# Asking for the first two weight slabs two tiles later, with their splits moved to the last tiles and the tail

### Which function is being tuned?

```python
for t in range(S):
    state = gamma[None, :, None, None] * state + np.einsum('bhd,bhe->bhde', k[:, :, t], v[:, :, t])
    y[:, :, t] = scale * np.einsum('bhd,bhde->bhe', q[:, :, t], state)
x = y.transpose(0, 2, 1, 3).reshape(B * S, H * D)
...
logits = x @ w_gate
expert_idx = np.argmax(logits, axis=1)
h = np.maximum(np.einsum('ecd,edf->ecf', disp, w1), 0.0)
y = np.einsum('ecf,efd->ecd', h, w2)
...
h = np.maximum(x @ w_in, 0.0)
return (h * h @ w_out).astype(np.float32)
```

### What was edited?

The two early slabs are asked for at tiles t = 7 and 9 in place of 5 and 7. ScalarE's four half copies move from t = 7, 8, 10, 11 to t = 9, 10, 11 and behind the last tile's row copy; VectorE makes one quarter split at t = 10, and the others behind the loop, three of them about the last tile's `choose` and four after the first block's input is split. TensorE's wait for the first slab's split and the two unread products behind it are dropped in front of the last routing; sixteen small unread products are put behind the first tile's scores. SyncE sends the rows of the last two tiles to `x_all` after the first block's gather has landed, with slab 2 asked for between them. Before it asks for slab 1 of the second block, it waits until that block's gather has landed.

```diff
@@ -383,7 +383,7 @@
                 if t + 3 < NT:
                     sp.wait_ge(scores_ready, t + 1)
                     load_kq(t + 3)
-                if t:
+                if t and t < NT - 1:
                     send_rows(t - 1)
                 if t + 3 < NT:
                     if chunk(t) < C - 1:
@@ -391,10 +391,11 @@
                     else:
                         sp.wait_ge(y_ready, t + 1)
                     load_kv(t + 3)
-            send_rows(NT - 1)
             for r in range(2):
                 sp.wait_ge(slots_landed[r], 16)
+            send_rows(NT - 2)
             load_slab(2)
+            send_rows(NT - 1)
             load_slab(3)
 
             def load_next(row, slab, i):
@@ -402,6 +403,10 @@
                     sp.dma_start(row_next[:, r:r + 1], slot_token[ds(row + r * P, P), :]).then_inc(row_next_landed, 16)
                 for j in range(RING):
                     sp.wait_ge(split_done, RING * i + j + 1)
+                    if isinstance(i, int) and j == 1:
+
+                        for r in range(2):
+                            sp.wait_ge(slots_landed[r], 32)
                     sp.dma_start(stage[:, j, :], slabs[ds((slab + j) * P, P), :]).then_inc(slab_landed[j], 16)
 
 
@@ -576,6 +581,11 @@
             def clear(lo, hi):
                 nc.scalar.memzero(y_sorted[:, lo * BANK:hi * BANK]).then_inc(y_cleared, 1)
 
+            def first_half(n):
+                j, half = n // 2, slice(n % 2 * SLAB // 2, (n % 2 + 1) * SLAB // 2)
+                act.wait_ge(slab_landed[j], 16)
+                nc.scalar.activation(w_hi[:, j, half], stage[:, j, half], ACT.Copy).then_inc(first_hi, 1)
+
             clear(14, 16)
             act.wait_ge(ones_ready, 1)
             nc.scalar.activation(parts[:, 0:1], ones[:, 0:1], ACT.Copy)
@@ -585,23 +595,22 @@
             for t in range(NT):
                 if chunk(t):
                     copy_state(t)
-                if t in (5, 7):
-                    load_slab((5, 7).index(t))
+                if t in (7, 9):
+                    load_slab((7, 9).index(t))
                 if t:
                     copy_rows(t - 1)
                 if t and t + 1 < NT and chunk(t + 1):
                     scale_q(t + 1)
-                if t in (7, 8, 10, 11):
-
-                    n = (7, 8, 10, 11).index(t)
-                    j, half = n // 2, slice(n % 2 * SLAB // 2, (n % 2 + 1) * SLAB // 2)
-                    act.wait_ge(slab_landed[j], 16)
-                    nc.scalar.activation(w_hi[:, j, half], stage[:, j, half], ACT.Copy).then_inc(first_hi, 1)
+                if t in (9, 10, 11):
+
+                    n = (9, 10, 11).index(t)
+                    first_half(n)
 
                 if t >= NT - 2:
                     act.wait_ge(v_scaled, NT - 2)
                     clear(2 * (t - NT + 2), 2 * (t - NT + 2) + 2)
             copy_rows(NT - 1)
+            first_half(3)
             clear(4, 8)
             act.wait_ge(y_ready, NT)
             act.wait_ge(state_ready, to_state(NT - 1))
@@ -830,15 +839,16 @@
                     nc.vector.tensor_copy(row_block[:, :], first_sum[:, :]).then_inc(row_first_ready, 1)
                 if t:
                     choose(t - 1)
-                if t in (8, 9, 10):
-                    split_first(t - 8)
+                if t == 10:
+                    split_first(0)
                 keep_y(t)
                 if t:
                     rank_tile(t - 1)
                     hot_slots(t - 1)
+            split_first(1)
+            split_first(2)
+            choose(NT - 1)
             split_first(3)
-            choose(NT - 1)
-            split_first(4)
             rank_tile(NT - 1)
 
 
@@ -864,7 +874,7 @@
                 dve.wait_ge(xt_hi_done, b + 1)
                 nc.vector.tensor_tensor(x_lo[:, 2 * b:2 * b + 2, 0:BLOCK], ps_late[:, b],
                                         x_hi[:, 2 * b:2 * b + 2, 0:BLOCK].bitcast(F32), ALU.subtract).then_inc(xt_split, 1)
-            for n in (5, 6, 7):
+            for n in (4, 5, 6, 7):
                 split_first(n)
 
             def plan_blocks():
@@ -1139,10 +1149,15 @@
 
 
             pe.wait_ge(ones_ready, 1)
-            for _ in range(32):
-                nc.tensor.matmul(ps[:, 4, 0:P], ones[:, :], ones[:, :], start=True, stop=True)
+            def unread(n):
+                for _ in range(n):
+                    nc.tensor.matmul(ps[:, 4, 0:P], ones[:, :], ones[:, :], start=True, stop=True)
+
+            unread(32)
             for t in range(NT):
                 scores(t)
+                if t == 0:
+                    unread(16)
                 if t == NT - 1:
                     first_rows(t - 2).then_inc(first_ready, 1)
                 elif t >= 2:
@@ -1157,12 +1172,6 @@
                     rank_rows(t - 1)
                 if chunk(t) < C - 1:
                     add_state(t)
-            def spin(n):
-
-                for _ in range(n):
-                    nc.tensor.matmul(ps[:, 4, :], w_hi[:, 0, 0:P], w_hi[:, 0, 0:BANK], start=True, stop=True)
-
-            pe.wait_ge(split_done, 1)
             def late_rows(t):
 
                 j = t - NT + LATE
@@ -1184,7 +1193,6 @@
                     nc.tensor.matmul(ps_late[:, k // 2, k % 2, r * P:r * P + m], slot_rows[0:m, r, k * P:(k + 1) * P],
                                      ident[0:m, 0:m], start=False, stop=False, skip_group_check=True)
 
-            spin(2)
             route(NT - 1)
             logits(NT - 1)
             late_rows(NT - 2)
```

### Where does the old version spend its time?

The page is one execution under the profiler, slowest core; times in us unless marked ns, Lnnn a source line. Parts: engine busy times, 40 slices in busy tenths (PEclk is TensorE's granted clock), DMA queues, the critical chain, the costliest instruction groups (busy, mean ns, idle before and its releaser), DMA issues.

```text
span 523.2 us, 8826 instructions
## 1 busy us (share of the span) xinstructions
PE 499.4 (95%) x3135; PEld 436.2 (83%) x3135; DVE 280.0 (54%) x522; ACT 267.2 (51%) x428; POOL 138.8 (27%) x123
## 2 busy tenths in 40 slices
PE   6999989799999999999999999999999999999993
PEld 6887868698999999999888888888888888888882
DVE  2676757868788688778562233444333236342111
ACT  3536757456767767577553443454433337333211
POOL 1433441011110110680142221352212235122212
PEclk8999989799999999999999999999999999999997
DMA  8999747555575674775652222226223223100002
GB/s 284 276 249 317 225 93 315 206 216 192 206 270 173 268 249 158 244 239 154 233 192 105 106 81 80 100 70 231 80 80 120 96 105 107 53 0 0 0 0 80
DMA packets 21750, 81.80 MB, mean 156 GB/s; under 512 B 7776, under 2 KB 8032, under 8 KB 14560
## 3 DMA queue, kind: packets, MB, share of 16 engines
q1 hardware_dynamic: 17408, 72.64, 40.8%
q0 software_dynamic: 4032, 6.78, 4.1%
q10 hardware_dynamic: 288, 2.10, 1.3%
HBM read 75.13 MB, written 6.36 MB: 156 GB/s over the span
## 4 chain that ended last, share of the span: by engine, by line
PE 79%; DMA 9%; DVE 3%; ACT 3%; issue 2%; POOL 1%; SPq 0%; POOLq 0%; DVEq 0%; ACTq 0%
PE ps L324 49%; PE ps L344 16%; PE ps L346 7%; DMA y_sorted<-tiles_in 6%; DMA slot_rows<-x_all,row_block 2%; PE ps L1083 1%; ACT w_hi L574 1%; PE ps L1066 1%; DMA slot_token<-token_i,slot_i 1%; PE ps L1074 1%; PE ps L1207 1%; DVE w_lo L752 1%; PE ps L1110 1%; PE ps L1093 1%; POOL out L531 1%
## 5 line engine op out<-in xcount | busy, mean ns | idle before, releaser
L324 PE MATMUL ps<-w_hi,h_split 128*128 128x512 f32 x384 | 125.1, 389 | 0.0
L752 DVE TENSOR_TENSOR w_lo<-stage,w_hi 128x2048 fp32r<-128x2048 f32 x46 | 104.7, 2288 | 33.8 <-ACT w_hi L574 33.8
L324 PE MATMUL ps<-x_split,w_hi 128*128 128x512 f32 x384 | 118.3, 389 | 0.7 <-DVE x_split L974 0.7
L526 POOL TENSOR_TENSOR square<-relu 128x512 f32<-128x512 f32 x48 | 64.1, 1336 | 190.3 <-ACT relu L719 190.0
L574 ACT ACTIVATE w_hi<-stage 128x2048 fp32r<-128x2048 f32 x54 | 102.2, 1907 | 11.8 <-PE ps L324 11.8
L1023 DVE TENSOR_TENSOR h_split<-square,h_split 128x512 fp32r<-128x512 f32 x48 | 33.2, 692 | 134.4 <-POOL square L526 134.4
L719 ACT ACTIVATE relu<-ps 128x512 f32<-128x512 f32 x48 | 28.6, 596 | 130.3 <-PE ps L324 130.3
L324 PEld LDWEIGHTS ps<-x_split,w_hi 128*128 128x128 f32 x384 | 72.0, 188 | 15.8 <-DVE x_split L974 1.0
L324 PEld LDWEIGHTS ps<-w_hi,h_split 128*128 128x128 f32 x384 | 72.1, 188 | 15.1
L344 PE MATMUL ps<-h_split,w_hi 128*128 128x440 f32 x256 | 83.1, 382 | 1.1 <-DVE w_lo L752 0.5
L344 PE MATMUL ps<-x_split,w_hi 128*128 128x440 f32 x256 | 79.5, 371 | 0.6 <-DVE x_split L865 0.6
(11 more groups left out here) (140 smaller groups left out, 518.9 us busy)
## 6 DMA issues: line engine op xcount, KB each, us to landing
stage<-slabs SPq DMA_DIRECT2D x54, 1024.0 KB, 4.8
y_sorted<-tiles_in SPq DMA_DIRECT2D x21, 512.0 KB, 8.8
x_all<-x_rows SPq DMA_DIRECT2D x12, 256.0 KB, 8.1
stage<-slabs ACTq DMA_DIRECT2D x2, 1024.0 KB, 11.6
y_sorted<-tiles_in SPq DMA_DIRECT2D x4, 256.0 KB, 7.0
cst<-consts SPq DMA_DIRECT2D x1, 549.0 KB, 6.6
slot_rows<-x_all,row_block POOLq DMA_INDIRECT x16
row_next<-slot_token SPq DMA_DIRECT2D x14, 0.5 KB, 2.5
```

Source lines behind the costliest of these rows:

```text
L324: done = nc.tensor.matmul(out_ap, w[a], x[b], start=first and n == 0, stop=last and n == 2)
L526: nc.gpsimd.tensor_tensor(square[:, f % 2, :], relu[:, f % 2, :], relu[:, f % 2, :], ALU.mult).then_inc(f_square, 1)
L752: nc.vector.tensor_tensor(w_lo[:, j, :], stage[:, j, :], w_hi[:, j, :].bitcast(F32), ALU.subtract).then_inc(split_done, 1)
```

### How long did it take before?

| | before |
|---|---|
| median of 3 runs | 528.21 us (527.66 to 529.16) |
| the profiled execution's own time | 524.99 us |
| its span in the profile | 523.2 us |
| PE busy | 499.4 us (95%) |
| DVE busy | 280.0 us (54%) |
| ACT busy | 267.2 us (51%) |
| POOL busy | 138.8 us (27%) |
| DMA | 81.80 MB, mean 156 GB/s |

### What happened to the run time?

New time over old: 1.0043, so close to no change.

The changed kernel takes 528.67 us (median of 20 runs, 525.41 to 531.04) against 526.93 us before (20 runs, 524.36 to 529.16). The ratio is 1.0043 (95% interval 1.0026 to 1.0060): slower by 0.43%, which is 2.3 us of 526.93. The medians themselves differ by 1.7 us.

The account below looks back on a forecast made before the run. Bound, from first tile to second expert block (first 107 us), by a chain of TensorE work, loads and gathers; later TensorE has no gaps. Sum: -1.1 - 1.5 - 2.8 = -5.4 us, so 522.8 us, between 519.5 and 527.0.

Parts of the forecast that it names:

- Step one: Tile loop: the eighth tile's 1.1 us wait for scaled q goes with early slabs asked for two tiles later; -1.1 us.
- Step two: Behind the last tile: 1.8 us wait for the first slab's split and 1.09 us of unread products go; counted -1.5 us.
- Step three: Second block's row gather: slabs 1 to 3 wait until it lands, against TensorE's 3.8 us idle; -2.8 us.
- The way named to the other side: Second slab lands after ScalarE reaches it, delaying last tile's row copies; held-back slabs stall second block: 531.1 us; slower: chance 0.07.

### Why was the prediction wrong?

The prediction was 522.8 us (519.5 to 527.0), 5.4 us faster than the 528.2 us then known; measured were 528.67 us against 526.93 us, slower by 0.43%.

**The main cause** is the first thing that the change does: the two slabs are asked for at tiles 7 and 9 in place of 5 and 7. In four pairs of kernels that differ in this alone, the late requests were slower by 0.43, 0.22, 0.18 and 0.35%, on average 0.30% or 1.6 us of the 2.3 us. Each interval is 0.2 to 0.35% wide to either side, so it is the four together that carry this, and the remaining 0.1% is not told from zero. How a late request costs time is read from single profiles, and they show two ways: the slabs share the DMA engines with the last tiles' loads (the changed kernel waited 2.25 us for the last tile's q), and the request for the first slab itself holds ScalarE (2.2 to 6.7 us at tile 7 in the five kernels with late requests, 0.39 us at tile 5 in the five with early ones; TensorE waited 0.5 to 4.9 us behind it). No run separates the two.

**Step one, the tile loop, -1.1 us: wrong in sign.** The prediction took the wait of 1.1 us for scaled q at t = 8 (the ninth tile; it says the eighth) for the price of the early slabs and let it vanish when they are asked for later. That wait did vanish. But the prediction didn't ask which loads would then be under way, nor what the request itself costs ScalarE there. The last tiles' loads were under way: from 50 to 60 us the slabs' queue, nearly empty before, now carried 1.41 MB against the tiles' 1.56 MB. In the changed kernel's profile the last tile's q, which before had landed only just in time (ScalarE waited 0.34 us for it), came 2.6 us later and kept TensorE waiting 2.25 us, the tile then ran at the lower clock, and the last v was scaled 2.6 us later. The first gather was issued 2.6 us later too, and the first block stands right behind it. In the other four kernels with late requests the last tile's q cost TensorE 0.5 us or less; there the held ScalarE cost it 1.5 to 4.9 us at tile 7. The Trainium skill ("DMA: Bandwidth & Descriptors", section "Queues, rings and completion order") says that each DMA engine takes turns between the queues that have work. The trace agrees: from 50 to 60 us the two queues had 52.5 and 51.6% of the engines' time.

**Step two, the dropped wait and unread products, counted -1.5 us: worth nothing.** These 2.9 us (a wait of 1.8 us for the first slab's split and 1.09 us of products nobody reads) were on the chain, but the first block also needs its gathered rows, and the prediction didn't compare the two. TensorE waited 0.7 us for those rows even before; with the 2.9 us gone it waits longer, 1.6 us in the changed kernel and 3.1 us with the early requests put back. In the latter the idle time also let the clock fall to 0.50, and the products of the rows took 2.0 and 3.2 us in place of 1.1 and 1.7. Unread products in the gap held the clock at 1.00, but the time stayed where it was (ratio 1.0019 against 1.0000), so the lower clock is seen but not shown to be what took the gain. With the requests, the sends and the second block's loads as before, and only the moved splits, the dropped wait and the unread products at the first tile left of the change, the kernel took 527.26 us (ratio 1.0020, 0.9989 to 1.0051): no gain shows. (In front of or between the steps of the last routing stand three quarter splits, not the four that the prediction counts.)

**Step three, holding slabs 1 to 3 of the second block until its gather has landed, -2.8 us: right in mechanism, wrong in sum.** The gather's last part took 5.1 us in place of 9.8, and TensorE's wait for the rows, 3.8 us before, was gone. But the held-back slabs did not come before the block asked for them, as the prediction had counted on: ScalarE waited 4.0 us for slab 1, and 3.0 us for the first block's slab 2, which is asked for behind the first gather and so moved with it. TensorE then waited 4.2 us for VectorE in the first and second block (`x_split`, `relu` and `h_split`), against 0.4 us before. Without the hold the kernel took 527.73 us (ratio 1.0025 against 1.0043, intervals overlapping): the hold is neither the gain predicted nor the loss measured.

**The way named to the other side** (531.1 us: the second early slab lands after ScalarE has reached it and holds up the copies of the last tile's rows, and the held-back slabs stall the block) had the right neighbourhood. The stall behind the held-back slabs came. For the early slabs themselves ScalarE waited only 0.2 us in the changed kernel; the tiles beside them came late, and the request held it. In the kernel with late requests whose sends and second-block loads are as before, it waited 4.1 us for the first slab, and TensorE 2.9 us behind it. A chance of 0.07 for a slower kernel was far too low for a step that moves 2 MB of reads next to the loads which end the stage.

**Left open:** why slab 2 took 7.9 us to land in place of 4.8. Sending the last rows earlier didn't cure it (7.8 us). Nor is it settled by a run which part of the chain from first gather over slab 2 to ScalarE and VectorE keeps the kernel with early requests from being faster than before; that the first gather and slab 2 stand on it is read from the chain of waits alone. In five of the eight experiments GpSimd's last wait before the first gather was 1.0 to 1.7 us for VectorE's `row_block`, the list of rows to gather, and not the scaling of the last v.

### What carries over to other kernels?

Moving a background load out of the way of one stage's loads puts it beside others: before counting a wait as saved, list what is under way at the new place, whether that stage still has slack behind it, and how long the request holds the engine that makes it. Removing a wait gains only until the consumer's next input is awaited; here TensorE already waited 0.7 us for a gather behind it. Where executions of one kernel spread over 1% or more, one part undone in several settings says more than one comparison.

### What did the runs show of the hardware?

The reads asked for right after the first gather had landed started slowly: from 80 to 85 us after the change the engines were 0.79 busy at only 85 GB/s, where 85 to 90 us moved 403 GB/s. In the kernel with requests and sends as before they were 0.83 busy at 53 GB/s, then 405 GB/s. The cause is not known.

One and the same kind of request, 1024 KB asked for by ScalarE, took 0.36 to 0.39 us of that engine 15 times and 2.2 to 6.7 us five times, each time for the first slab at tile 7; TensorE's wait behind it was the excess over 1.73 us to the hundredth.

The granted clock stood at 0.50 (1.2 GHz) from 80 to 85 us behind a gap of 2.45 us, and at 1.00 (2.4 GHz) in the kernel with 24 and 12 small unread products in front of the two halves of the gathered rows.
